# Two chained feed-forward layers in float32: who splits the second layer's input, and in which order the tail and the start run

**Profile.** How to read it: one execution, slowest core, us unless ns; L and a number is a source line. 1 busy time by engine, 2 the same in 40 slices (tenths; PEclk the granted TensorE clock), 3 DMA queues, 4 the chain that set the end, 5 groups by cost and what they waited for, 6 DMA issues and landing times. The chain is left out here.

```text
span 1394.1 us, 14800 instructions
## 1 busy us (share of the span) xinstructions
PE 1324.5 (95%) x4800; PEld 699.2 (50%) x4800; DVE 1107.4 (79%) x1204; ACT 979.4 (70%) x1161; POOL 326.0 (23%) x150
## 2 busy tenths in 40 slices
PE   2999999999999999999999999999999999999876
PEld 1445555555555555555555555555555555545332
DVE  5228888888888888888888888888888888877885
ACT  4237767777776777777777777777777777776774
POOL 3202222222222222222222222222222222222222
PEclk9999999999999999999999999999999999999998
DMA  8100000000000000000000000000000000000000
GB/s 207 38 12 0 11 1 23 1 12 12 1 23 0 23 0 11 11 0 23 0 23 0 11 11 0 23 0 23 0 11 12 1 12 1 12 0 12 0 12 11
DMA packets 32883, 20.37 MB, mean 15 GB/s; under 512 B 10321, under 2 KB 30801, under 8 KB 32849
## 3 DMA queue, kind: packets, MB, share of 16 engines
q1 hardware_dynamic: 32372, 19.93, 5.2%
q10 hardware_dynamic: 477, 0.01, 0.0%
HBM read 13.64 MB, written 6.29 MB: 14 GB/s over the span
## 5 line engine op out<-in xcount | busy, mean ns | idle before, releaser
L675 POOL TENSOR_TENSOR work<-work 128x1024 f32<-128x1024 f32 x128 | 303.6, 2372 | 1006.1 <-ACT work L430 1003.1
L271 PE MATMUL acc_a<-g,down 128*128 128x512 f32 x1024 | 477.9, 608 | 0.0
L271 PEld LDWEIGHTS acc_a<-g,down 128*128 128x128 f32 x1024 | 183.6, 190 | 293.5 <-issue 293.5
L571 DVE TENSOR_TENSOR work<-work,h 128x1024 f32<-128x1024 f32 x128 | 156.4, 1222 | 187.8 <-ACT work L430 187.6
L277 PE MATMUL acc_b<-g,down 128*64 128x512 f32 x1024 | 272.6, 608 | 31.1 <-DVE x_a_lo L589 16.0
L426 ACT ACTIVATE work<-h,par 128x1024 f32<-128x1024 f32 x128 | 142.8, 1116 | 182.3 <-PE h L265 181.6
L257 PE MATMUL h<-x_a_hi,up_a_hi 128*128 128x512 f32 x512 | 234.7, 458 | 25.5 <-DVE x_b L561 16.8
L456 ACT ACTIVATE work<-work 128x1024 f32<-128x1024 f32 x128 | 136.2, 1064 | 154.8 <-POOL work L675 152.9
L258 PE MATMUL h<-x_a_lo,up_a_hi 128*128 128x512 f32 x512 | 201.8, 394 | 0.0
L259 PE MATMUL h<-x_a_hi,up_a_lo 128*128 128x512 f32 x512 | 201.2, 393 | 0.0
L260 PE MATMUL h<-x_b,up_b_hi 128*128 128x512 f32 x512 | 200.6, 392 | 0.0
(11 more groups left out here) (75 smaller groups left out, 979.3 us busy)
## 6 DMA issues: line engine op xcount, KB each, us to landing
out<-y_out SPq DMA_DIRECT2D x16, 384.0 KB, 2.5
x_in_a<-in_x SPq DMA_DIRECT2D x16, 256.0 KB, 2.8
down<-in_moe_w_out SPq DMA_DIRECT2D x8, 384.0 KB, 6.1
x_in_b<-in_x SPq DMA_DIRECT2D x32, 64.0 KB, 2.5
work<-in_moe_w_in SPq DMA_DIRECT2D x8, 256.0 KB, 6.3
work<-in_moe_w_in SPq DMA_DIRECT2D x16, 128.0 KB, 6.6
wts<-in_weight ACTq DMA_DIRECT2D x2, 0.4 KB
wts<-in_weight SPq DMA_DIRECT2D x2, 1.3 KB
```

The source lines that it names most:

```text
L271: last = mm(l.acc_a[:], l.down[:, f, 0:P], l.g[:, slot, k, :], start=f == 0, stop=f == STEPS - 1)
L571: tt(tu, tu, h, ALU.mult).then_inc(t2_ready, 1)
L675: tt(m, sq[(s - LAG_RATIO) % 2], seed, ALU.mult).then_inc(m_ready, 1)
```

**Old kernel.**

| | before |
|---|---|
| median of 3 runs | 1391.59 us (1391.28 to 1391.95) |
| the profiled execution's own time | 1396.26 us |
| its span in the profile | 1394.1 us |
| TensorE busy | 1324.5 us (95%) |
| VectorE busy | 1107.4 us (79%) |
| ScalarE busy | 979.4 us (70%) |
| GpSimd busy | 326.0 us (23%) |
| TensorE busy from 0 to 30 us | 6.44 us |
| TensorE busy from 250 to 333 us | 81.80 us |
| TensorE busy from 1320 to 1345 us | 19.13 us |

**Reference program.**

```python
# x (2, 4096, 192), weight (8, 7): causal depthwise filter, taps = softmax(weight) of each head
out = np.einsum('hk,bskhg->bshg', softmax(weight), windows_of_7(x)).reshape(8192, 192)
h = out @ moe_w_in                       # (8192, 192) @ (192, 2048)
x2 = (h / (1 + np.exp(-1.702 * h))) @ moe_w_out          # (2048, 192)
h = x2 @ moe2_w_in
P = a[0] + a[1]*h + a[2]*h**2 + a[3]*h**3
Q = 1 + abs(b[0])*abs(h) + abs(b[1])*h**2
y = (P / (Q + 1e-6)) @ moe2_w_out
```

**Patch.**

- In step 0 of a tile VectorE, not ScalarE, makes the high part of x2's b part and right after it the low part, as its first work of the step. It waits for a new semaphore that TensorE raises after the last down product of the b part, before those of the a part. In step 1 TensorE's b-part down products wait for the b part's split, and its a-part down products for the rest of it.
- In the tail layer 2's up products use layer 1's banks in odd steps and layer 2's in even steps, and TensorE does the up products of step n+1 before the down products of step n. ScalarE makes the next step's linear term (`t1`) before it makes the squares `s1` and `s2`, and GpSimd's `m` waits for `z1` as well.
- At the start GpSimd makes no low parts of the weights until the first tile's input is split; VectorE makes those of the first chunk. The second transpose goes to another bank, and VectorE evacuates it.

```diff
@@ -30,6 +30,7 @@
 S_XT = (7, 0)
 S_X1 = 6
 S_X2 = 0
+X2_HI = 1
 S_ACC2 = 3
 S_YT = (5, 6)
 S_WEIGHTS2 = (0, 2, 4, 5)
@@ -156,8 +157,9 @@
         root_ready = sem("root_ready"); abs_ready = sem("abs_ready"); halo_cleared = sem("halo_cleared")
         setup_dve = sem("setup_dve"); setup_act = sem("setup_act")
         h1_ready = sem("h1_ready"); g1_ready = sem("g1_ready"); g1_used = sem("g1_used")
+        acc1_b_done = sem("acc1_b_done"); x2_b_hi_done = sem("x2_b_hi_done")
         x2_hi_done = sem("x2_hi_done"); x2_lo_done = sem("x2_lo_done")
-        h2_ready = sem("h2_ready"); h2_read = sem("h2_read")
+        h2_ready = sem("h2_ready"); h2_read = sem("h2_read"); t1_ready = sem("t1_ready")
         q_ready = sem("q_ready"); seed_ready = sem("seed_ready"); t2_ready = sem("t2_ready")
         t3_ready = sem("t3_ready"); m_ready = sem("m_ready"); s1_ready = sem("s1_ready")
         s2_ready = sem("s2_ready"); z1_ready = sem("z1_ready"); z2_ready = sem("z2_ready")
@@ -168,6 +170,14 @@
         def live(duo):
 
             return not isinstance(duo, int) or 0 <= duo < TOTAL
+
+        def alone(n):
+
+            return isinstance(n, int) and n >= TOTAL
+
+        def h2_banks(n):
+
+            return L1.h if alone(n) and n % 2 else L2.h
 
         def tile_live(tile):
             return not isinstance(tile, int) or 0 <= tile < TILES
@@ -250,19 +260,19 @@
         def _(pe):
             mm = nc.tensor.matmul
 
-            def up(l, d, p):
+            def up(l, banks, d, p):
 
                 for k in range(2):
-                    h, cols = l.h[:, k, :], slice((2 * d + k) * P, (2 * d + k + 1) * P)
+                    h, cols = banks[:, k, :], slice((2 * d + k) * P, (2 * d + k + 1) * P)
                     mm(h, l.up_a_hi[:, cols], l.x_a_hi[:, p, :], start=True, stop=False)
                     mm(h, l.up_a_hi[:, cols], l.x_a_lo[:, p, :], start=False, stop=False)
                     mm(h, l.up_a_lo[:, cols], l.x_a_hi[:, p, :], start=False, stop=False)
                     mm(h, l.up_b_hi[:, cols], l.x_b[:, p, :], start=False, stop=False)
 
-            def up_rest(l, d, p, k):
+            def up_rest(l, banks, d, p, k):
 
                 f, rows = 2 * d + k, slice(l.lo_row, l.lo_row + DB)
-                return mm(l.h[:, k, :], up_b_lo[rows, f * P:(f + 1) * P], l.x_b[rows, p, :], start=False, stop=True)
+                return mm(banks[:, k, :], up_b_lo[rows, f * P:(f + 1) * P], l.x_b[rows, p, :], start=False, stop=True)
 
             def down_a(l, d, slot):
 
@@ -283,8 +293,9 @@
                     for j in range(BLOCKS):
                         last = nc.tensor.transpose(turned[:, j * P:(j + 1) * P], x_in_a[:, j, :], ident[:])
                 else:
+                    bank = L1.h[:, 0, :] if isinstance(tile, int) and tile == 0 else turned
                     for j in range(BLOCKS // 2):
-                        last = nc.tensor.transpose(turned[:, j * P:(j + 1) * P],
+                        last = nc.tensor.transpose(bank[:, j * P:(j + 1) * P],
                                                    x_in_b[:, j, :, :].rearrange("p h d -> p (h d)"), ident[:])
                 last.then_inc(x_transposed, 1)
 
@@ -296,6 +307,22 @@
                     nc.tensor.transpose(turned[:, j * P:(j + 1) * P], y_a[:, block * P:(block + 1) * P], ident[:])
                 nc.tensor.transpose(turned[:, 2 * P:3 * P], y_b[:, half * P:(half + 1) * P], ident[:])\
                     .then_inc(y_transposed, 1)
+
+            def up_alone(n):
+
+                u = n - LAG_UP2
+                if not live(u):
+                    return
+                d, p, banks = u % DUOS, u // DUOS % 2, h2_banks(n)
+                if d == 0:
+                    pe.wait_ge(x2_hi_done, X2_HI * (u // DUOS + 1))
+                    pe.wait_ge(x2_lo_done, 2 * (u // DUOS + 1))
+                if n == TOTAL + 1:
+                    pe.wait_ge(g1_ready, TOTAL)
+                pe.wait_ge(t3_ready, u if n == TOTAL else u - 1)
+                up(L2, banks, d, p)
+                up_rest(L2, banks, d, p, 0)
+                up_rest(L2, banks, d, p, 1).then_inc(h2_ready, 1)
 
             def step(i, s, p):
                 n = i * DUOS + s
@@ -320,32 +347,35 @@
                         pe.wait_ge(x1_hi_done, 4 * (i + 1))
                         pe.wait_ge(x1_lo_done, 3 * (i + 1))
                     wait(pe, g1_ready, n)
-                    up(L1, s, p)
-                if live(u):
+                    up(L1, L1.h, s, p)
+                if live(u) and not alone(n):
                     if isinstance(u, int) and u == 0:
                         pe.wait_ge(w2_hi, CHUNKS)
                         pe.wait_ge(w2_lo, 2 * CHUNKS)
                     if d2 == 0:
-                        pe.wait_ge(x2_hi_done, 2 * i)
+                        pe.wait_ge(x2_hi_done, i)
                         pe.wait_ge(x2_lo_done, 2 * i)
                     wait(pe, t3_ready, u)
-                    up(L2, d2, p2)
+                    up(L2, L2.h, d2, p2)
                 for k in range(2):
                     if live(n):
-                        last1 = up_rest(L1, s, p, k)
-                    if live(u):
-                        last2 = up_rest(L2, d2, p2, k)
+                        last1 = up_rest(L1, L1.h, s, p, k)
+                    if live(u) and not alone(n):
+                        last2 = up_rest(L2, L2.h, d2, p2, k)
                 if live(n):
                     last1.then_inc(h1_ready, 1)
-                if live(u):
+                if live(u) and not alone(n):
                     last2.then_inc(h2_ready, 1)
+                if alone(n):
+                    if n == TOTAL:
+                        up_alone(n)
+                    up_alone(n + 1)
                 e1, e2 = (s - LAG_DOWN1) % DUOS, (s - LAG_DOWN2) % DUOS
                 if live(v1):
                     if isinstance(v1, int) and v1 < DUOS and e1 % 2 == 0:
                         pe.wait_ge(down1_loaded[e1 // 2], 16)
                     if e1 == 0:
-                        wait(pe, x2_hi_done, 2 * i)
-                        wait(pe, x2_lo_done, 2 * i)
+                        wait(pe, x2_lo_done, 2 * i - 1)
                     pe.wait_ge(g1_ready, v1 + 1)
                 if live(v2):
                     if isinstance(v2, int) and v2 == 0:
@@ -357,16 +387,21 @@
                     if live(v2):
                         down_b(L2, e2, (s - LAG_DOWN2) % 2, k)
                     if live(v1):
-                        down_b(L1, e1, (s - LAG_DOWN1) % 2, k)
+                        last_b = down_b(L1, e1, (s - LAG_DOWN1) % 2, k)
+                        if e1 == DUOS - 1 and k == 1:
+                            last_b.then_inc(acc1_b_done, 1)
                 if live(v1):
+                    if e1 == 0:
+                        wait(pe, x2_hi_done, i)
+                        wait(pe, x2_lo_done, 2 * i)
                     down_a(L1, e1, (s - LAG_DOWN1) % 2).then_inc(g1_used, 1)
                 if live(v2):
                     down_a(L2, e2, (s - LAG_DOWN2) % 2).then_inc(g2_used, 1)
 
             pe.wait_ge(ident_ready, 1)
             transpose_x(0, 0)
-            pe.wait_ge(x_evacuated, 1)
             transpose_x(0, 1)
+            pe.wait_ge(x_evacuated, 2)
             for i in range(FIRST):
                 for s in range(DUOS):
                     step(i, s, i % 2)
@@ -415,19 +450,24 @@
                 fn(l.up_a_hi[:, cols], stage_a[:, cols], ACT.Copy)
                 fn(l.up_b_hi[:, cols], stage_b[:, cols], ACT.Copy).then_inc(done, 1)
 
+            def linear(n, k, slot):
+
+                act.wait_ge(h2_ready, k + 1)
+                wait(act, z1_ready, k - 1)
+                fn(t1[slot], h2_banks(n)[:], ACT.Identity, scale=scale_a3, bias=par[:, 2:3]).then_inc(t1_ready, 1)
+
             def step(i, s, p):
                 n = i * DUOS + s
                 k, v, t = n - LAG_UP2, n - LAG_RATIO, i - 1
                 if live(k):
                     if isinstance(k, int) and k == 0:
                         act.wait_ge(w2_lo, 2 * CHUNKS)
-                    act.wait_ge(h2_ready, k + 1)
-                    wait(act, z1_ready, k - 1)
-                    fn(t1[(s - LAG_UP2) % 2], L2.h[:], ACT.Identity, scale=scale_a3, bias=par[:, 2:3])
+                    if not alone(n) or n == TOTAL:
+                        linear(n, k, (s - LAG_UP2) % 2)
                     wait(act, m_ready, k - 1)
-                    fn(sq[(s - LAG_UP2) % 2], L2.h[:], ACT.Square, scale=scale_root)
+                    fn(sq[(s - LAG_UP2) % 2], h2_banks(n)[:], ACT.Square, scale=scale_root)
                     wait(act, q_ready, k)
-                    fn(ab, L2.h[:], ACT.Abs, scale=scale_b0).then_inc(h2_read, 1)
+                    fn(ab, h2_banks(n)[:], ACT.Abs, scale=scale_b0).then_inc(h2_read, 1)
                 e = n - LAG_GELU
                 if live(e):
                     act.wait_ge(h1_ready, e + 1)
@@ -436,7 +476,6 @@
                 if s == S_X2 and tile_live(t):
```

(33 more changed lines are left out.)

**Forecast.** The prediction took TensorE to set the pace in the middle, a GpSimd and ScalarE ring in the tail, and the filter at the start. 1391.6 - 15 - 5 - 4.5 gave about 1367 us, range 1360 to 1377.

**Effect.** The kernel now needs 1.5% less time.

| | before | after |
|---|---|---|
| median | 1391.77 us (4 runs, 1391.28 to 1393.49) | 1371.99 us (4 runs, 1370.77 to 1372.90) |
| ratio | | 0.9853 (95% interval 0.9837 to 0.9869) |
| the profiled execution's own time | 1396.26 us | 1370.77 us |
| its span | 1394.1 us | 1368.5 us |
| TensorE busy | 1324.5 us (95%) | 1321.6 us (97%) |

The change makes the kernel 19.8 us faster. The two spans differ by 25.6 us: the profiled execution of before was itself 4.5 us above that kernel's median. So the traces tell where time went, and the medians how much of it is kept.

What follows compares the result with a forecast made beforehand.

Steps and rivals of the forecast that it cites:

- The boundary: Middle, at each tile's boundary: TensorE's 14 waits for x2's low part, 16.0 us; 15 us of them expected to go.
- The danger: Each tile: extra wait ahead of VectorE's chain delays g and next up products 1.5 us or more, giving 1396 us; slower 0.03.
- The start: Before the first product: filter operations no longer stretched by GpSimd's work, first product near 21 us, 4.5 us earlier.
- The tail: Last steps: 7.45 us in place of 8.37, nine steps give 8.3 us, less 3.5 for the first; net 5 us.
- This payback: First tail step: b part's split and last layer 1 down products come after two up rounds, costing some 3.5 us.

**Why the prediction was right, and where it missed.**

The forecast was 1367 us (1360 to 1377); measured were 1371.99 us, ratio 0.9853 (0.9837 to 0.9869). The main cause is the one that it named. At each tile's boundary TensorE waited 1.0 to 1.2 us, 14 times, 16.0 us in all, until layer 1's result in its two banks had been split into the high and low parts of layer 2's input x2. The change moves the shared bank's part to VectorE, into idle time one step earlier, and lets the down products on that bank begin before the other bank is split. With this part alone the kernel took 1375.71 against 1391.22 us, 15.5 us less (11.1 to 17.5), and the stretch from the first to the fifteenth split shrank by 15.4 us. That is over three quarters of the gain.

- The boundary, predicted at 15 us of 16: right, in size too. The danger that it named, that VectorE's longer chain would make g (layer 2's activations, which the down products read) late, came within 0.14 us at the boundary looked at: g ends at 317.43 and TensorE wants it at 317.57. No new wait for g appears in the middle.
- The start, predicted at 4.5 us from taking GpSimd's work away from beside VectorE's filter: the mechanism was right. The filter's operations fell from 1.75 to 0.74 us once GpSimd no longer worked beside them, and ScalarE's third chunk of weights became the limit: in a second profile of the changed kernel that chunk began 1.1 us earlier (17.00 in place of 18.11 us), and so did the first product (20.44 in place of 21.56). The first product came at 21.56 in place of 25.33 us, 3.8 us earlier. With the start alone changed the kernel took 1388.75 us, 2.5 us less (1.3 to 4.0): the term was about 2 us too large. The Trainium skill, page "SBUF — State Buffer", section "Who interferes with whom", says that a VectorE instruction with two inputs in SBUF contends with a GpSimd instruction that reads SBUF; the trace agrees, with 1.75 against 0.74 us.
- The tail (the last steps, with layer 2 alone), predicted at 5 us from nine steps of 7.45 in place of 8.37 us less 3.5 us for the first one: this is the step that failed. The kernel without the new tail took 1371.08 us, the whole change beside it 1371.07; the new tail alone took 1393.39 against 1391.22 us before (ratio 0.9995 to 1.0019).

Why the tail's term was so far off can be read by holding the trace of the whole change against that of the kernel without the new tail. The shorter steps are there: 7.46 in place of 8.45 us. Seven steps gain 6.9 us, with 53.43 (1342.11 - 1288.68) against 60.28 us; the prediction counted nine steps and 8.3 us. The first three steps cost 1.9 us more (28.50 against 26.65), since the last down products of layer 1 now stand behind two rounds of up products: TensorE then waits 4.7 us for the low part of x2 and runs at half pace (products 0.43 us apart in place of 0.23) for some 3 us behind that wait. This payback had been foreseen, at 3.5 us. The end had been left out of the sum. GpSimd's product of the last duo (pair of blocks of hidden features) now waits for VectorE's z1, a factor of the rational function, as well, so that the last two products are 7.35 us apart in place of 5.41: 1.9 us. In a kernel without that one wait the last g started 1.4 us earlier. And from the last product to the end of the kernel it takes 19.04 in place of 17.63 us, 1.4 us more: the last down products ran in part at half pace (2.67 us and 2.90 us in place of 1.93 and 1.98). 6.9 - 1.9 - 1.9 - 1.4 leaves 1.7 us in these traces, and nothing in the medians.

The clock's part in it shows in the executions as well. With the new tail alone, the two executions whose mean granted clock was 0.995 took 1390.17 and 1391.25 us, and the three with 0.991 took 1394.17 to 1395.76; the kernel before read 0.997 in all 19. Time and clock move together, but no kernel changed the clock alone, so how much of the tail's gain it takes is not shown.

The 25.6 us between the two profiled spans are 5.8 more than the 19.8 between the medians, and nearly all of this excess is chance of the two profiled executions. The first split of x2 stood 9.1 us earlier in the profile after, which is 5.3 us more than the earlier first product explains. That excess is the half-pace stretch behind the first product, which ended at about 41 us in the profiled execution of before (the prediction read 42) and near 25.5 us in that of after. But a second profile of the same changed kernel kept the half pace until about 36 us, and the kernel with the split alone, whose start is the old one, was at full pace 3 us behind its first product (24.89 and 28.0 us). So the length of the stretch is not the change's doing.

The single parts' gains, 15.5 + 2.5 - 2.2, add up to 15.8 us, less than the whole's 19.8 to 20.6; the intervals of the parts are wide enough for most of that difference. Part of it has a place in the traces. All these kernels carry the new semaphore behind ScalarE's linear term. In the two with the old split, TensorE's 14 boundary waits add up to 16.9 and 17.0 us in place of 16.0, and 1128.2 us lie between the first and the fifteenth split in place of 1127.5: 0.7 us lost in each. Beside them the new split, with 1112.1 us, is worth 16.1. The tail steps of the kernels with the old tail are 8.45 in place of 8.37 us. What of the rest is real stays open.

**What to carry to other kernels.**

A short wait that comes once a tile, on the engine that sets the pace, is worth its sum, if what it waits for can be split by the bank that each successor needs and the earlier part can be made in another engine's idle time. Check what margin is left: here it was 0.14 us. When a ring in a drain gets shorter, price the drain's first and last steps apart from the regular ones: here they took back 5.2 of 6.9 us in the traces, and all of it in the medians. And before a difference at the start of a trace is booked as a gain, compare the profiled execution's own time with its kernel's median: here 1396.26 against 1391.77 us.

**What the runs showed of the hardware that was not expected.**

TensorE's pace behind its first product varies from execution to execution of one program. Products of 512 columns stood 0.43 us apart, which is 1.2 GHz, and later 0.23 us, which is close to 2.4 GHz; in two profiles of the changed kernel the slow stretch ended near 25.5 us and near 36 us, with the first product at 21.56 and 20.44 us. Two windows of the slower of the two (us, TensorE busy and products, granted clock, DMA share, GB/s), and a group of four down products in each:

```profile
30.00:36.00 6.00, 6.00 (x9) 1.00 0.96 273
36.00:42.00 6.00, 6.00 (x21) 1.00 0.21 66
...
31.32 3.67 PE L287 MATMUL acc_b<-g,down 128*64 128x512 f32 x4
...
40.16 1.93 PE L287 MATMUL acc_b<-g,down 128*64 128x512 f32 x4
```

The granted clock reads 1.00 in both stretches, yet the same group takes 3.67 us in the first and 1.93 in the second. (The counts, 9 and 21, do not compare the pace by themselves, since the first window holds mostly the longer down products.) Only the length of like products and the distance between them show the pace here. The Trainium skill, page "TensorE: Matmul & The Clock Gate", section "What's actually happening", says that the number of slow matmuls at a kernel's start changes from run to run of the same kernel; these two profiles agree, with about 4 and about 15 us at half pace.

In the tail the granted clock does fall, in the changed kernel from 1340 to 1360 us (the same columns), and the last down products are slow:

```profile
1340.00:1360.00 20.00, 14.89 (x23) 0.76 0.00 0
...
1355.52 2.67 PE L287 MATMUL acc_b<-g,down 128*64 128x512 f32 x4 [3.49 <-DVE g L630]
...
1358.12 2.90 PE L281 MATMUL acc_a<-g,down 128*128 128x512 f32 x4
```

TensorE had waited 3.6 us for g before 1340.73 and 3.5 us before 1355.52. In the kernel before the clock fell as well, to 0.76 from 1370 to 1380 us behind a wait of 4.5 us, but it was back before the last down products, which took 1.93 and 1.98 us and began only 0.5 us after their g was done (1383.04 and 1382.51). So the half pace cost at most 0.5 us in that place, and more in the changed kernel, where it fell on the last down products themselves.
